# Splitting the feed-forward weights in the feed-forward stage instead of in the attention stage

## What was changed

The raw buffer of one block is gone. Both weight matrices are loaded in full precision into buffers of their own (wi_raw and wo_raw, which stand where the halves stood), with no load waiting for a split. Blocks 0 to 3 are column blocks of w_in, blocks 4 to 7 row blocks of w_out. The maxima, scales and halves leave the attention stage. VectorE takes 16 partial maxima behind the outputs of the experts' last three tiles. The feed-forward stage forms one scale for each matrix and makes the halves two steps ahead (w_in) and one step ahead (w_out) of their use in the first group. Where four scales were applied by block, one is applied.

```diff
@@ attention, SyncE @@
         def load_block(b):
-            i, u = b // 2, b % 2
-            wait(sp, wlow_done, 4 * b)
...
+            if b < BLK:
+                at = slice(b * WI, (b + 1) * WI)
+                sp.dma_start(t.wi_raw[:, :, at], t.w_in.rearrange("(c p) f -> p c f", p=P)[:, :, at]).then_inc(wio_in[b], 16)
             else:
...
+                r = slice((b - BLK) * FC2 // BLK, (b - BLK + 1) * FC2 // BLK)
+                sp.dma_start(t.wo_raw[:, r, :], t.w_out.rearrange("(c p) n -> p c n", p=P)[:, r, :]).then_inc(wio_in[b], 16)
@@ attention, TensorE @@
-            if n % 4 == 1 and 4 < n < 36:
-                pe.wait_ge(wtop_done, n // 4)
...
-            if n % 4 == 3 and n < 32:
-                spread_max(n // 4)
@@ attention, ScalarE @@
-            if n % 4 == 0 and 4 <= n <= 32:
-                high(n // 4 - 1, 2)
-                high(n // 4 - 1, 3)
...
-            if n % 4 == 3 and n < 32:
-                high(n // 4, 0)
-                high(n // 4, 1)
@@ attention, VectorE @@
-            b, step = divmod(n - 2, 4)
-            live = 0 <= b < 2 * PAIRS
-            if live and step == 0:
-                block_half_max(b, 0)
-            if live and step == 2:
-                block_low(b, 0)
-                block_low(b, 1)
...
-            if live and step == 1:
-                block_top(b)
...
-            if live and step == 0:
-                block_half_max(b, 1)
-            if live and step == 1:
-                block_split(b)
-            if live and step == 2:
-                block_low(b, 2)
-                block_low(b, 3)
@@ experts, VectorE @@
+        def part_max(k):
+
+            if k < 2 * BLK:
+                part = t.wi_raw[:, :, k * F2 // (2 * BLK):(k + 1) * F2 // (2 * BLK)]
+            else:
+                r0 = (k - 2 * BLK) * FC2 // (2 * BLK)
+                part = t.wo_raw[:, r0:r0 + FC2 // (2 * BLK), :]
+            v.tensor_reduce(t.io_max[:, k:k + 1], part, AX.XY, ALU.max, apply_absolute_value=True)
+
...
+            if past is not None:
+                for piece in ((range(0, 5), range(5, 10)), (range(10, 16), ()))[past][u]:
+                    part_max(piece)
@@ feed-forward, TensorE @@
+        def spread_weights():
+
+            pe.wait_ge(io_done, 1)
+            for k in range(2):
+                mm = m.matmul(ps_o[:, 0, k * P:(k + 1) * P], io_top[:, k:k + 1].broadcast_to([P, P]), t.ident[:],
+                              start=True, stop=True)
+            mm.then_inc(io_ps, 1)
...
+            if first:
+                pe.wait_ge(wi_low_done, f + 1)
...
+            if isinstance(g, int) and g == 0:
+                pe.wait_ge(wo_low_done, f + 1)
@@ feed-forward, ScalarE @@
+        def wi_high(f):
+            a.activation(wi16[:, 0, :, columns(f)], t.wi_raw[:, :, columns(f)], ACT.Copy,
+                         scale=io_scale[:, 0:1]).then_inc(wi_high_done, 1)
+
+        def wo_high(f):
+            a.activation(wo16[:, 0, f, :], t.wo_raw[:, f, :], ACT.Copy, scale=io_scale[:, 1:2]).then_inc(wo_high_done, 1)
...
+                if isinstance(g, int) and g == 0:
+                    if f + 2 < FC2:
+                        wi_high(f + 2)
+                    if f + 1 < FC2:
+                        wo_high(f + 1)
...
+        act.wait_ge(io_ready, 1)
+        wi_high(0)
+        wi_high(1)
+        wo_high(0)
@@ feed-forward, VectorE @@
+        def wi_low(f):
+            dve.wait_ge(wi_high_done, f + 1)
+            v.scalar_tensor_tensor(wi16[:, 1, :, columns(f)], t.wi_raw[:, :, columns(f)], io_scale[:, 0:1],
+                                   wi16[:, 0, :, columns(f)], ALU.mult, ALU.subtract).then_inc(wi_low_done, 1)
+
+        def wo_low(f):
+            dve.wait_ge(wo_high_done, f + 1)
+            v.scalar_tensor_tensor(wo16[:, 1, f, :], t.wo_raw[:, f, :], io_scale[:, 1:2], wo16[:, 0, f, :],
+                                   ALU.mult, ALU.subtract).then_inc(wo_low_done, 1)
...
+                if isinstance(g, int) and g == 0:
+                    if f + 2 < FC2:
+                        wi_low(f + 2)
+                    if f + 1 < FC2:
+                        wo_low(f + 1)
...
+        v.tensor_reduce(io_top[:], t.io_max[:].rearrange("p (k b) -> p k b", k=2), AX.X, ALU.max).then_inc(io_done, 1)
+        dve.wait_ge(io_ps, 1)
+        link(v.tensor_reduce(io_top[:], ps_o[:, 0, 0:2 * P].rearrange("p (k s) -> p k s", k=2), AX.X, ALU.max))
+        scale_from_max(link, v, io_top[:], io_bits[:], io_scale[:], io_inv[:])
+        link(v.tensor_scalar(o_scale[:], io_inv[:, 1:2], io_inv[:, 0:1], 1.0 / DOWN, ALU.mult, ALU.mult))
+        dve.sem_inc(io_ready, 1)
+        wi_low(0)
         largest(0)
         scales(0)
...
+        wi_low(1)
+        wo_low(0)
```

More of the change, by code:

```diff
@@ L211, in attention @@
     pT = arena(1, 5 * P)
-    w_raw = arena(1, KC * WI)
     kp2 = arena(1, TILES * 2 * D).rearrange("p (c u d) -> p c u d", c=TILES, u=2)
@@ L270, in attention @@
     w_part = sb("w_part", [P, 2, 4])
[L272 to L277, removed]
     ps_q = psum("ps_q", [P, 512])
@@ L294, in attention @@
     cols_ps = sem("cols_ps")
-    half_done = sem("half_done")
     part_done = sem("part_done")
@@ L332, in attention @@
     pad_out = sem("pad_out")
-    wio_in = sem("wio_in")
-    wmax_done = sem("wmax_done")
+    wio_in = [sem(f"wio_in{b}") for b in range(2 * BLK)]
     wtop_ps = sem("wtop_ps")
[L336 to L339, removed]
     dve_seq = sem("dve_seq")
@@ L370, in whole @@
         return x[:, 0:E * n].rearrange("p (e t) -> p e t", e=E)
-    def w_parts(b, k):
-        i, u = b // 2, b % 2
[L375 to L380, removed]
     @block.sync
@@ L412, in load_block @@
         def load_block(b):
-            i, u = b // 2, b % 2
-            wait(sp, wlow_done, 4 * b)
-            if u == 0:
-                sp.dma_start(w_raw.rearrange("p (c f) -> p c f", c=KC),
-                             t.w_in.rearrange("(c p) f -> p c f", p=P)[:, :, i * WI:(i + 1) * WI]).then_inc(wio_in, 16)
-            else:
-                sp.dma_start(w_raw.rearrange("p (c n) -> p c n", c=FC2),
-                             t.w_out.rearrange("(c p) n -> p c n", p=P)[:, :, i * WO:(i + 1) * WO]).then_inc(wio_in, 16)
+            if b < BLK:
+                at = slice(b * WI, (b + 1) * WI)
+                sp.dma_start(t.wi_raw[:, :, at], t.w_in.rearrange("(c p) f -> p c f", p=P)[:, :, at]).then_inc(wio_in[b], 16)
+            else:
+                r = slice((b - BLK) * FC2 // BLK, (b - BLK + 1) * FC2 // BLK)
+                sp.dma_start(t.wo_raw[:, r, :], t.w_out.rearrange("(c p) n -> p c n", p=P)[:, r, :]).then_inc(wio_in[b], 16)
         load_chunk(0, "k", 0)
@@ L474, in _ @@
             sp.wait_ge(x_out[u], 16 * TILES * (PAIRS // 2))
+        for b in range(2 * BLK):
+            sp.wait_ge(wio_in[b], 16)
     @block.gpsimd
@@ L729, in turn_tables @@
             mm.then_inc(cols_ps, 1)
[L731 to L735, removed]
         def spread_expert_max():
@@ L835, in gate_exponentials @@
             a.activation(z[:, 0:n], z[:, 0:n], ACT.Exp, scale=-1.0).then_inc(gate_exp, 1)
[L837 to L840, removed]
         copy_kT(0, 0)
@@ L989, in send_to @@
             v.tensor_tensor(base[:], base[:], ps_m[:, E * n:E * n + E], ALU.add).then_inc(based, 1)
[L991 to L1016, removed]
         def expert_max(k, c):
@@ L1115, in _ @@
                     v.tensor_reduce(t.wmax[:, k:k + 1], w_part[:, k, :], AX.X, ALU.max).then_inc(t.wmax_done, 1)
-            if live and step == 0:
-                block_half_max(b, 1)
-            if live and step == 1:
-                block_split(b)
-            if live and step == 2:
-                block_low(b, 2)
-                block_low(b, 3)
             if n == NTL:
-                dve.wait_ge(wtop_ps, 2 * PAIRS + 1)
+                dve.wait_ge(wtop_ps, 1)
                 v.tensor_reduce(t.wtop[:], ps_q[:, 0:2 * P].rearrange("p (k s) -> p k s", k=2), AX.X, ALU.max).then_inc(t.wtop_done, 1)
@@ L1470, in feed_forward @@
     yinv = sb("yinv", [P, 2])
[L1471 to L1475, removed]
+    h_scale = sb("h_scale", [P, 2])
+    io_top = sb("io_top", [P, 2])
+    io_bits = sb("io_bits", [P, 2], I32)
+    io_scale = sb("io_scale", [P, 2])
+    io_inv = sb("io_inv", [P, 2])
+    o_scale = sb("o_scale", [P, 1])
+    wi16 = sb("wi16", [P, 2, KC, F2], F16)
+    wo16 = sb("wo16", [P, 2, FC2, DM], F16)
     ps_o = psum("ps_o", [P, GT, 512])
@@ L1498, in feed_forward @@
     warmed = sem("f_warmed")
+    io_done = sem("f_io_done")
+    io_ps = sem("f_io_ps")
+    io_ready = sem("f_io_ready")
+    wi_high_done = sem("f_wi_high_done")
+    wi_low_done = sem("f_wi_low_done")
+    wo_high_done = sem("f_wo_high_done")
+    wo_low_done = sem("f_wo_low_done")
     first_high = sem("f_first_high")
@@ L1505, in feed_forward, with columns @@
     block = ctx.enter_context(nc.Block())
+    def columns(f):
+        return slice(f * P, (f + 1) * P)
     def chunk(x, k):
@@ L1571, in hidden @@
```

(36 more changed lines are left out.)

## The program it belongs to

```python
# q, k, v: (8, 8, 576, 64)
k_p = k.reshape(B, H, S // 8, 8, D).mean(axis=3)
v_p = v.reshape(B, H, S // 8, 8, D).mean(axis=3)
attn = softmax((q @ k_p.T) / sqrt(D))
x = (attn @ v_p)            # -> (4608, 512)
# one of 8 experts for each row: w1 (8, 512, 1024), w2 (8, 1024, 512)
e_idx = argmax(x @ w_gate, axis=1)
h = maximum(x[mask] @ w1[e], 0.0)
out[mask] = gate_w[mask, None] * eom[mask, e, None] * (h @ w2[e])
# feed-forward network: w_in (512, 2048), w_out (2048, 512)
h = x @ w_in
g = h * (1.0 / (1.0 + exp(-h)))
return g @ w_out
```

## The kernel as it stood

| what | value |
|---|---|
| device time, median of 3 | 1594.98 us |
| profiled execution, its own time | 1596.96 us |
| its span | 1595.2 us |
| TensorE busy (PE) | 1462.8 us, 92% |
| VectorE busy (DVE) | 815.0 us, 51% |
| ScalarE busy (ACT) | 583.2 us, 37% |
| GpSimd busy (POOL) | 229.0 us, 14% |

### Its profile

How to read it: one execution, slowest core, us unless ns; L and a number is a source line. 1 busy time by engine, 2 the same in 40 slices (tenths; PEclk the granted TensorE clock), 3 DMA queues, 4 the chain that set the end, 5 groups by cost and what they waited for, 6 DMA issues and landing times. The chain is left out here.

```text
span 1595.2 us, 26865 instructions
## 1 busy us (share of the span) xinstructions
PE 1462.8 (92%) x8305; PEld 786.8 (49%) x8306; DVE 815.0 (51%) x1427; ACT 583.2 (37%) x867; POOL 229.0 (14%) x328
## 2 busy tenths in 40 slices
PE   5887975599989899999959999999999999999998
PEld 4776764344444454555424444444444444444443
DVE  4888897776777766333333342525243434343323
ACT  2554543255444445343323232323232232323222
POOL 5755722011111122111100000000000000000000
PEclk9988887899999999999979999999999999999999
DMA  9585742444233331111110010101000000000000
GB/s 293 117 252 171 236 149 107 146 149 150 86 144 137 135 116 40 53 40 47 47 66 27 1 54 0 53 0 39 14 26 26 26 26 26 26 26 0 25 2 27
DMA packets 55561, 123.90 MB, mean 78 GB/s; under 512 B 4432, under 2 KB 20816, under 8 KB 53200
## 3 DMA queue, kind: packets, MB, share of 16 engines
q1 hardware_dynamic: 45904, 91.55, 17.4%
q0 software_dynamic: 9600, 31.63, 5.7%
HBM read 91.35 MB, written 31.81 MB: 77 GB/s over the span
## 5 line engine op out<-in xcount | busy, mean ns | idle before, releaser
L1585 PE MATMUL ps_o<-wo,act 128*128 128x512 f16 x1728 | 396.5, 379 | 0.9 <-DVE act L1718 0.9
L1572 PE MATMUL ps_hf<-yT,wi 128*128 (+1 forms) x1728 | 396.7, 379 | 0.0
L1713 DVE SCALAR_TENSOR_TENSOR act_f<-ps_hf,unit,sig 128x512 f32<-128x512 f32 x144 | 108.1, 750 | 376.7 <-ACT sig L1636 376.1
L1585 PEld LDWEIGHTS ps_o<-wo,act 128*128 128x128 f16 x1728 | 168.9, 98 | 205.3 <-DVE act L1718 1.9
L1572 PEld LDWEIGHTS ps_hf<-yT,wi 128*128 128x128 f16 x1728 | 167.9, 98 | 194.6 <-issue 0.3
L1294 PE MATMUL ps_he<-w,xT_e 128*128 x960 | 225.8, 394 | 25.8 <-ACT xT_e L1369 15.4
L1636 ACT ACTIVATE sig<-ps_hf,h_scale 128x512 f32<-128x512 f32 x144 | 99.0, 688 | 384.5 <-PE ps_hf L1572 384.5
L1323 PE MATMUL ps_ye<-w,hT_e 128*128 x960 | 213.7, 379 | 1.3 <-ACT hT_e L1341 1.3
L1294 PEld LDWEIGHTS ps_he<-w,xT_e 128*128 128x128 f16 x960 | 95.7, 101 | 150.7 <-issue 49.4
L1718 DVE TENSOR_TENSOR act<-act_f,act 128x512 f16<-128x512 f32 x144 | 99.7, 692 | 106.8 <-ACT act L1647 106.8
L1323 PEld LDWEIGHTS ps_ye<-w,hT_e 128*128 128x128 f16 x960 | 92.2, 98 | 105.6 <-issue 1.8
(11 more groups left out here) (218 smaller groups left out, 1293.8 us busy)
## 6 DMA issues: line engine op xcount, KB each, us to landing
raw<-in_moe_w SPq DMA_DIRECT2D x16, 2048.0 KB, 8.3
x_sb<-x_sorted POOLq DMA_DIRECT2D x44, 258.0 KB, 3.0
raw<-in_k SPq DMA_DIRECT2D x12, 768.0 KB, 9.5
raw<-in_v SPq DMA_DIRECT2D x12, 768.0 KB, 11.7
y_in<-y_rows SPq DMA_DIRECT2D x9, 1024.0 KB, 4.8
out<-o_sb SPq DMA_DIRECT2D x9, 1024.0 KB, 3.8
w<-in_q SPq DMA_DIRECT2D x8, 640.0 KB, 8.8
w<-in_q SPq DMA_DIRECT2D x8, 512.0 KB, 9.8
```

The costliest lines, as they stand in the source:

```text
L1572: mm = m.matmul(ps_h[:, f % 2, :], t.wi16[:, wh, c, f * P:(f + 1) * P], yT[:, par, (2 * c + yh) * GROUP:(2 * c + yh + 1) * GROUP] if isins ...
L1585: mm = m.matmul(ps_o[:, j, :], act16[ah][f % 2][:, j * P:(j + 1) * P], t.wo16[:, wh, f, :], start=(f == 0 and ah + wh == 0), stop=(f == FC ...
L1713: v.scalar_tensor_tensor(act_f[f % 2][:], ps_h[:, f % 2, :], unit[:, b:b + 1], sig[f % 2][:], ALU.mult, ALU.mult).then_inc(act_done, 1)
```

## On the chip

Change in run time: -2.4%.

The changed kernel took 1556.2 us, the median of 4 runs (1553.05 to 1559.42), against 1594.3 us for the kernel before in its 4 runs (1592.93 to 1596.26). The ratio is 0.976, with a 95% interval of 0.9737 to 0.9783: about 38 us faster, outside the predicted range of 1569 to 1591. The profiled execution took 1556.03 us and its span is 1554.5 us.

A forecast was written before the change was run, and what follows sets the result against it. No engine was taken to bind attention alone: TensorE and VectorE wait for each other every tile, TensorE's 31.8 idle us capping the gain. The prediction wrote 1595 - 16 + 3 + 1 = 1581 us, range 1569 to 1591.

The forecast's parts named there:

- Where it acts: Attention stage, hand-over and network's first group; in attention some 56 us of VectorE's 171.78 us go, with its transfer waits.
- The size of the gain in the loop: Attention stage, 40 to 240 us: at most TensorE's 31.8 idle us can return at the same clock; half taken, 16 us.
- this term of 16 us: Attention stage: half of TensorE's 31.8 idle us taken as the gain from a shorter VectorE chain.
- ScalarE and TensorE's own order still hold part: Attention stage: the reason given for taking only half of the 31.8 us, 16 us gained.
- The wait for weight transfers: Attention stage: VectorE's 9.5 us of waiting for weight transfers, in the same chain, goes too.
- The hand-over: Experts to feed-forward network: last six of sixteen maxima, 7.3 us, follow the last y_sb; the load starts 3 us later.
- The first group: Network's first group: two more halves of about 0.8 us per side engine and step fit; 1 us added for the start.
- The other side: TensorE and ScalarE hold attention, shorter VectorE chain returns nearly nothing, late work costs 6 us: 1600 us; chance of slower 0.04.
- the sum of the terms for the later stages: After the attention stage: 3 us added for the hand-over and 1 us for the first group's start.

## Looking back

### Why the prediction was right in its direction and wrong in its size

**The main cause.** The kernel is faster because VectorE lost 56.9 us of work in the attention loop of 36 tiles, where it and TensorE depend on each other in every tile, and because its waits for late weight blocks went too. The loop went from 229.7 to 188.1 us. With all the work back in the loop and the loads left free the kernel took 1589.57 us; with VectorE's part of the work alone back, 1587.85 us, which is 31.7 us over the changed kernel's 1556.2 us. With the old loads alone back and none of the work it took 1569.7 us, 13.5 us over. The two overlap: 31.7 + 13.5 = 45.2 us, where the whole difference is 38.1 us. TensorE's waits that VectorE ended fell from 25.7 to 10.7 us in the loop and were back at 28.2 us with VectorE's work alone back.

**Where it acts: right.** The prediction put the gain in the attention stage, named about 56 us of VectorE's work, and named the wait for weight transfers in the same chain. The trace has 185.33 us of VectorE in the loop before and 128.39 us after.

**The size of the gain in the loop: the step that failed.** The prediction held that TensorE's idle time from 40 to 240 us, 31.8 us, was the most that could come back "at the same clock", took half of it, 16 us, and left the clock out. The loop returned 41.6 us, so this term of 16 us failed, in two ways:

- The idle share. Of 35.3 us of idle time in the whole loop 22.0 went, nearly two thirds and not half. What is left, 13.3 us, includes 7.1 us in front of the key transposes, where TensorE waits for VectorE's routing sums; that wait was 6.1 us before and did not go.
- The clock, which was not in the sum at all. TensorE's busy time fell by 19.6 us. The removed spread matmuls (16 records) were 3.7 us of that; the other 15.9 us are the same matmuls made shorter. The granted clock of the loop rose from 0.90 to 0.97, a mix of stretches at 1.2 and at 2.4 GHz, as its idle time fell. The kernel with VectorE's work alone put back shows which came first: no instruction was added on TensorE, and yet its clock fell to 0.89 and its busy time rose by 10.6 us. The Trainium skill, in TensorE: Matmul & The Clock Gate, Part 1, says that the array's clock has two states and that the gate follows how busy the engine has been lately. This trace agrees: clock 0.97 with 7% of the loop idle, 0.90 with 15%. In one place of the kernel before, TensorE was busy for 1.59 of 3.60 us while VectorE stood waiting for a weight block, and the clock was at the lower level for the 6.8 us that followed. TensorE was busy at the lower level for 36.4 us of the loop before, for 9.9 us after the change and for 37.8 us with VectorE's work alone back. Output matmuls of one shape (128x243) took 613 ns there and 368 ns at the higher level. By these figures the clock made about 10 us (an estimate) of the 15.9 us, and about as much of the 10.6 us; what shortened the matmuls by the other 5 us or so stays open.

So 31.8 us was no upper bound: TensorE's busy us in a loop in which it waits are partly a result of the waiting.

The sum has a slip besides: 1595 - 16 + 3 + 1 is 1583 us, not the 1581 us that was forecast. Either figure is far above the measured 1556.2 us.

**"ScalarE and TensorE's own order still hold part": no reason for half.** ScalarE's part of the removed work was not what held the loop: putting the high halves on ScalarE and the spread matmuls back on top of VectorE's share moved the median by 1.7 us only, which is inside the spread of the executions. What is left of TensorE's idle time, 13.3 us, is 38% of what there was.

**The wait for weight transfers: right as a cause, and not given a term of its own.** VectorE's 9.5 us of waiting for blocks were mentioned and then folded into the half. With the old loads back and none of the work, taking out only this wait returned 7.5 us (1569.7 to 1562.16 us, four executions of each). The late blocks came from the coupling: a load was asked for only when the halves of the block before were done.

**The hand-over: right.** Predicted was that the last six maxima, placed behind the last expert output, make the network's first load 3 us later; measured were 2.2 us. They ran in 6.84 us and not in 7.3 us, and the load followed the last of them by 0.3 us and not by 1 us.

**The first group: right.** Predicted was that making the halves there costs 1 us; the feed-forward stage is 0.3 us longer (784.5 against 784.2 us), with 13.9 us more on VectorE and 19.1 us more on ScalarE in it, all of it in their idle time.

**The other side: did not come.** It said that a shorter VectorE chain returns nearly nothing. The kernel with that chain at its old length took 31.7 us more.

Left open: the sum of the terms for the later stages. From the last query transpose to the feed-forward stage the changed kernel is 0.8 us longer, though the hand-over alone is 2.2 us longer; so 1.4 us came back elsewhere, and no run tells where.

### What to carry to other kernels

Background work put into the gaps of a pipelined loop is not free because its engine has gaps. In the changed kernel VectorE is idle for 59.7 of the loop's 188.1 us, yet 55.0 us of work put back on it made the loop 28.9 us longer and the kernel 31.7 us slower, and dealing the work out more evenly over the tiles changed nothing. Where two engines depend on each other in every tile, expect more than half of such work's duration to come back when it is moved. The same kind of work cost next to nothing in the feed-forward stage, where TensorE is busy for 98% of the time. When the idle time of TensorE changes, take the clock into the sum with it, and do not use its idle time as the ceiling of a gain.

A wait for data that only the background work needs should not stand in the program order of an engine that the foreground depends on, unless the data has long landed: one such wait stopped VectorE for 5.84 us here.

### What the runs showed that had not been expected

The idle time that VectorE's work caused on TensorE cost more than half as much again in TensorE's busy time. In the loop with only VectorE's share of the old work back, the 28.9 us are 18.3 us of idle time (31.6 against 13.3 us) and 10.6 us of longer matmuls.

The old low halves took 1.40 or 1.41 us for two at most places and up to 3.72 us at others. The slowest pair lies beside additions on GpSimd, here from 55.5 to 61 us of the kernel before:

```profile
56.26 3.22 POOL L544 TENSOR_TENSOR raw<-raw 128x768 f32<-128x768 f32 x2
56.31 3.72 DVE L1016 SCALAR_TENSOR_TENSOR wi<-w,wscale,wi 128x512 f16<-128x512 f32 x2
...
59.56 0.92 POOL L562 TENSOR_TENSOR w<-raw 128x192 f32<-128x192 f32 x1
```

After 205 us, when the sums of keys and values on GpSimd are over, all eight low halves take 741 to 746 ns each:

```profile
L1016 DVE SCALAR_TENSOR_TENSOR wi<-w,wscale,wi x4: 741/744/746, 205.8 to 211.7; 128x512 f16<-128x512 f32 x4
L1016 DVE SCALAR_TENSOR_TENSOR wo<-w,wscale,wo x4: 741/744/746, 233.4 to 239.2; 128x512 f16<-128x512 f32 x4
```

The Trainium skill, in GPSIMD Engine Reference, 1. Specifications, says that GpSimd shares its way to SBUF with VectorE and that the two collide when a VectorE instruction has two SBUF inputs. The low half has two (the raw weights and the high half), and the trace agrees in the main: the 24 low halves with no addition beside them took 740 to 750 ns, and of the eight beside one six took 1.09 to 2.31 us. The maxima of the same weights read one SBUF input, and all 16 took 1.21 or 1.22 us, two of them beside an addition for their whole length. Over the 32 low halves it is 27.8 us against 16 x 1.41 = 22.6 us, so about 5 us of VectorE's removed time. No run here took the additions away to show it.
